# Three groups of first products ahead in the second MLP, with weight-sum parts, an x load and one sum moved

### Which function is being tuned?

```python
def _moe2_ref(x, w_tok1, w_tok2, w_ch1, w_ch2):
    xt = x.transpose(0, 2, 1)
    h = np.maximum(xt @ w_tok1, 0.0) @ w_tok2
    u = x + h.transpose(0, 2, 1)
    h2 = np.maximum(u @ w_ch1, 0.0) @ w_ch2
    return (u + h2).astype(np.float32)
```

### What was edited?

- In the second MLP, products 1 and 2 of the first two groups, and then of a third, are made ahead of product 6 of group 0 (PE, ACT and DVE orders); `first_product` has three buffers in place of two.
- On DVE, `take` of the first tile comes before the token sums' parts, `take(u2, 0)` comes later, and in every group `lo(c22)` comes before `take(c12)`.
- The high and low parts of the weight sums are made at half steps 33 to 45, before 34 to 47.
- The load of the second half of x for batch 0 of phase B is issued ahead of the last weight.
- The second of the six sums with the low part of x is on DVE in place of GpSimd, with a semaphore of its own, and the transpose of that tile comes one step earlier on PE.

```diff
@@ -67,12 +67,12 @@
 STD_AT = 42
 
 SUMS_OF_W_AT, THIRD_AT = 14, 24
-SUM_HI_AT, SUM_LO_AT = {34: 0, 38: 1, 42: 2, 46: 3}, {36: 0, 40: 1, 44: 2, 47: 3}
+SUM_HI_AT, SUM_LO_AT = {33: 0, 37: 1, 41: 2, 44: 3}, {34: 0, 38: 1, 42: 2, 45: 3}
 THIRD, SUM1, SUM2, SUM4 = range(4)
 GROUPS = NF // 2
-PRODUCTS = [(m, 0) for m in (1, 2)]
+PRODUCTS = [(m, g) for g in range(2) for m in (1, 2)]
 for _g in range(GROUPS):
-    PRODUCTS += [(m, _g + 1) for m in (1, 2) if _g + 1 < GROUPS] + [(m, _g) for m in (6, 7, 4, 5, 3)]
+    PRODUCTS += [(m, _g + 2) for m in (1, 2) if _g + 2 < GROUPS] + [(m, _g) for m in (6, 7, 4, 5, 3)]
 MADE = {2: ("c11",), 6: ("u2",), 7: ("u3",), 4: ("c21",), 5: ("c22", "u4"), 3: ("c12",)}
 TAKES = [(name, g) for m, g in PRODUCTS if m > 1 for name in MADE[m]]
 TILES = [(name, g) for name, g in TAKES if name[0] == "c"]
@@ -215,6 +215,7 @@
     assert o <= 3 * MB
     o = 3 * MB
     suml = sb("suml", [P, 4, GC], o, F32R); o += 4 * GC * 4
+    o_zh = o
     zh = sb("zh", [P, 2, DM], o, F32R); o += 2 * DM * 4
     zl = sb("zl", [P, 2, DM], o, F32R); o += 2 * DM * 4
     assert o <= 4 * MB
@@ -227,7 +228,8 @@
         (o_nh + XB + HALF * 4, o_a + 4 * MB + 3 * HALF * 4, o_u + XB + 4 * HALF * 4, o_u + XB + 5 * HALF * 4))]
     tiles = sb("tiles", [P, 4, HALF], o_a + 4 * MB)
     partial = [sb("partial0", [P, HALF], o_a + 4 * MB + 4 * HALF * 4), sb("partial1", [P, HALF], o_un)]
-    first_product = sb("first_product", [P, 2, HALF], o_un + HALF * 4)
+    first_product = [sb(f"first_product{i}", [P, HALF], at_) for i, at_ in enumerate(
+        (o_un + HALF * 4, o_un + 2 * HALF * 4, o_zh))]
     assert o_a + 4 * MB + 5 * HALF * 4 <= o_un and SPLIT_W <= 5 * HALF
 
     low_banks = [nc.alloc_psum_tensor(f"bank{i}", [P, 512], F32) for i in range(2)]
@@ -281,8 +283,8 @@
         sem, ["x2_hi", "x2_lo", "z_done", "z_hi", "z_lo", "mixed", "mixed_read", "u2_ready", "u2_transposed", "u2_hi",
               "u2_lo"])
 
-    s_sum, s_shi, s_slo, s_ur, s_t, s_thi, s_tlo, s_prod, s_first, s_take = map(
-        sem, ["weight_sum_ready", "weight_sum_hi", "weight_sum_lo", "u2_turned_copied", "token_sum_ready", "token_sum_hi",
+    s_u2d, s_sum, s_shi, s_slo, s_ur, s_t, s_thi, s_tlo, s_prod, s_first, s_take = map(
+        sem, ["u2_ready_dve", "weight_sum_ready", "weight_sum_hi", "weight_sum_lo", "u2_turned_copied", "token_sum_ready", "token_sum_hi",
               "token_sum_lo", "product_done", "first_product_copied", "product_taken"])
 
     UA = 12
@@ -543,7 +545,8 @@
             def load_x2(b, half):
                 sp.wait_ge(s_mid, MID_PRIMED + 32 * (b + 1))
                 if b:
-                    sp.wait_ge(s_u2, NC * b)
+                    sp.wait_ge(s_u2, 5 * b)
+                    sp.wait_ge(s_u2d, b)
                 elif half:
                     sp.wait_ge(s_hp, MLP * B)
                 else:
@@ -621,10 +624,10 @@
             store_mid(B - 1, 0)
             sp.wait_ge(s_slo, 1)
             load_x2(0, 0)
+            load_x2(0, 1)
             sp.wait_ge(s_mid, MID_PRIMED + 32 * (B - 1))
             sp.wait_ge(s_slo, 4)
             load_weight(NA + NB_ - 1)
-            load_x2(0, 1)
             store_mid(B - 1, 1)
             for b in range(1, B):
                 for half in range(2):
@@ -738,7 +741,7 @@
                     pool.wait_ge(s_sum, 5 if i else 4)
                 weight_lo(2 * NA + i)
             with pool.Fori(0, B) as b:
-                for t in range(NC):
+                for t in (0, 2, 3, 4, 5):
                     pool.wait_ge(s_half, b * NC + t + 1)
                     pool.tensor_tensor(u2[:, t, :], u2[:, t, :], x2l[:, t, :].bitcast(F32), ALU.add
                                        ).then_inc(s_u2, 1)
@@ -983,9 +986,9 @@
 
             def copy_first(b, g):
                 act.wait_ge(s_prod, b * len(PRODUCTS) + PRODUCTS.index((1, g)) + 1)
-                if g >= 2:
-                    act.wait_ge(s_take, b * TK + made("u2", g - 2))
-                act.activation(first_product[:, g % 2, :], product_bank(1, g), ACT.Copy).then_inc(s_first, 1)
+                if g >= 3:
+                    act.wait_ge(s_take, b * TK + made("u2", g - 3))
+                act.activation(first_product[g % 3][:, :], product_bank(1, g), ACT.Copy).then_inc(s_first, 1)
 
             def tile_hi(b, i):
                 act.wait_ge(s_take, b * TK + made(*TILES[i]))
@@ -1009,14 +1012,16 @@
                 copy_first(b, 0)
                 split_u2(b, 3)
                 split_u2(b, 4)
+                tile_hi(b, 0)
                 copy_first(b, 1)
-                tile_hi(b, 0)
                 split_u2(b, 5)
                 token_sum_hi(b, 2)
                 tile_hi(b, 1)
+                copy_first(b, 2)
                 for n in (3, 4, 1):
                     token_sum_hi(b, n)
-                for i in range(2, MLP):
+                tile_hi(b, 2)
+                for i in range(3, MLP):
                     if TILES[i][0] == "c11":
                         copy_first(b, TILES[i][1])
                     tile_hi(b, i)
@@ -1570,7 +1575,7 @@
             def take(b, name, g):
 
                 m = next(m for m, names in MADE.items() if name in names)
-                add = {"c11": first_product[:, g % 2, :], "u2": first_product[:, g % 2, :], "u3": partial[0][:, :],
+                add = {"c11": first_product[g % 3][:, :], "u2": first_product[g % 3][:, :], "u3": partial[0][:, :],
                        "c21": partial[1][:, :], "c22": partial[1][:, :], "u4": partial[0][:, :],
                        "c12": partial[0][:, :]}[name]
                 if name[0] == "c":
@@ -1612,6 +1617,10 @@
                 dve.wait_ge(s_out, b * 32 + OUT_PRIMED)
                 dve.wait_ge(s_mid, MID_PRIMED + 32 * B)
                 for t in range(NC):
+                    if t == 3:
+                        dve.wait_ge(s_half, b * NC + 2)
+                        dve.tensor_tensor(u2[:, 1, :], u2[:, 1, :], x2l[:, 1, :].bitcast(F32), ALU.add
+                                          ).then_inc(s_u2d, 1)
                     dve.wait_ge(s_mix, b * NC + t + 1)
                     dve.tensor_tensor(u2[:, t, :], bank[MIX_BANKS[t]][:, 0:DM], x2h[:, t, :].bitcast(F32), ALU.add
                                       ).then_inc(s_half, 1)
@@ -1623,38 +1632,39 @@
                     if more and i in (7, 11):
                         split_x2(b + 1, i // 11)
 
+                take(b, "c11", 0)
                 token_sums12(b, 3)
+                lo("c11", 0)
+                token_sums12(b, 4)
                 split_u2(b, 3)
-                take(b, "c11", 0)
-                token_sums12(b, 4)
-                lo("c11", 0)
                 token_sums12(b, 5)
                 take(b, "c11", 1)
-                token_sum_lo(b, 2)
                 token_sum3(b)
                 lo("c11", 1)
+                token_sum_lo(b, 2)
                 token_sum4(b)
+                split_u2(b, 4)
+                split_u2(b, 5)
+                take(b, "c11", 2)
                 token_sum_lo(b, 3)
                 token_sum_lo(b, 4)
-                take(b, "u2", 0)
-                split_u2(b, 4)
-                split_u2(b, 5)
+                lo("c11", 2)
                 token_sum_lo(b, 1)
                 for g in range(GROUPS):
                     if g:
-                        if g + 1 < GROUPS:
-                            take(b, "c11", g + 1)
+                        if g + 2 < GROUPS:
+                            take(b, "c11", g + 2)
                         lo("c12", g - 1)
-                        take(b, "u2", g)
-                        if g + 1 < GROUPS:
-                            lo("c11", g + 1)
+                    take(b, "u2", g)
+                    if g and g + 2 < GROUPS:
+                        lo("c11", g + 2)
                     take(b, "u3", g)
                     take(b, "c21", g)
                     lo("c21", g)
                     take(b, "c22", g)
                     take(b, "u4", g)
+                    lo("c22", g)
                     take(b, "c12", g)
-                    lo("c22", g)
                 lo("c12", GROUPS - 1)
                 mlp2_sum(b, 0)
                 mlp2_sum(b, 1)
@@ -1976,7 +1986,10 @@
 
                 def turn(t):
 
-                    pe.wait_ge(s_u2, b * NC + t + 1)
+                    if t == 1:
+                        pe.wait_ge(s_u2d, b + 1)
+                    else:
+                        pe.wait_ge(s_u2, b * 5 + (0, 2, 3, 4, 5).index(t) + 1)
                     for k in range(KT):
                         mm = pe.transpose(bank[2 + t][:, k * P:(k + 1) * P], u2[:, t, k * P:(k + 1) * P],
                                           ident[:, :])
@@ -1996,31 +2009,34 @@
                     mix(t, 1).then_inc(s_mix, 1)
                     if t == 3:
                         turn(0)
+                        turn(1)
                     if t == 4:
-                        turn(1)
                         turn(2)
                 pe.wait_ge(s_ulo, b * NC + 3)
```

(17 more changed lines are left out.)

### What did one profiled run look like?

How to read it: one execution, slowest core, us unless ns; L and a number is a source line. 1 busy time by engine, 2 the same in 40 slices (tenths; PEclk the granted TensorE clock), 3 DMA queues, 4 the chain that set the end, 5 groups by cost and what they waited for, 6 DMA issues and landing times.

```text
span 884.5 us, 15286 instructions
## 1 busy us (share of the span) xinstructions
PE 869.1 (98%) x5314; PEld 833.5 (94%) x5314; DVE 543.5 (61%) x1303; ACT 353.8 (40%) x899; POOL 189.5 (21%) x321
## 2 busy tenths in 40 slices
PE   9999999999999999999999989999999999999998
PEld 6789999999999999999999988999899989998997
DVE  6778876468766567675544257554755575557445
ACT  2866774336654256643224334221432133213221
POOL 4743543024331133340105402000200020002000
PEclk9999999999999999999999999999999999999999
DMA  9951220031210402200080121001100110010001
GB/s 231 308 184 40 62 61 28 24 98 51 75 26 28 120 29 62 61 28 1 1 275 2 55 89 55 1 1 54 53 0 0 53 53 0 0 53 0 0 0 54
DMA packets 15004, 51.25 MB, mean 58 GB/s; under 512 B 1488, under 2 KB 6384, under 8 KB 13008
## 3 DMA queue, kind: packets, MB, share of 16 engines
q1 hardware_dynamic: 14368, 47.35, 17.4%
q0 software_dynamic: 576, 3.15, 1.0%
HBM read 41.07 MB, written 9.44 MB: 57 GB/s over the span
## 4 chain that ended last, share of the span: by engine, by line
PE 89%; DVE 5%; ACT 3%; issue 2%; DMA 1%; DVEq 0%; POOL 0%; SPq 0%; ACTq 0%
PE bank L1670 14%; PE bank L1672 14%; PE bank L1671 14%; PE pair L1670 10%; PE pair L1671 10%; PE pair L1672 10%; PE pair L1688 4%; PE bank L1707 3%; PE bank L1716 2%; PE pair L1697 2%; PE bank L1863 1%; PE bank L1816 1%; PE bank L1677 1%; ACT tested L815 1%; PE bank L1712 1%
## 5 line engine op out<-in xcount | busy, mean ns | idle before, releaser
L993 ACT ACTIVATE hh<-tiles 128x384 fp32r<-128x384 f32 x96 | 50.4, 525 | 181.4 <-DVE tiles L1586 181.3
L1417 DVE SCALAR_TENSOR_TENSOR hl<-bank,hh 128x384 fp32r<-128x384 f32 x96 | 53.3, 555 | 112.7 <-ACT hh L911 112.6
L1670 PE MATMUL bank<-nh,w1h 128*128 128x384 f32 x288 | 101.7, 353 | 0.0
L1670 PE MATMUL pair<-w2h,hh 128*128 128x384 f32 x288 | 101.1, 351 | 0.5 <-DVE u L1300 0.5
L1672 PE MATMUL bank<-nh,w1l 128*128 128x384 f32 x288 | 96.9, 336 | 0.0
L1671 PE MATMUL bank<-nl,w1h 128*128 128x384 f32 x288 | 96.8, 336 | 0.0
L1672 PE MATMUL pair<-w2h,hl 128*128 128x384 f32 x288 | 96.8, 336 | 0.0
L1671 PE MATMUL pair<-w2l,hh 128*128 128x384 f32 x288 | 96.8, 336 | 0.0
L911 ACT ACTIVATE hh<-bank 128x384 fp32r<-128x384 f32 x96 | 46.8, 488 | 102.6 <-PE bank L1672 102.2
L743 POOL TENSOR_TENSOR u<-u,x2l 128x384 f32<-128x384 f32 x24 | 23.6, 1014 | 275.2 <-DVE u L1616 275.2
L1670 PE MATMUL pair<-w4h,hh 128*128 128x384 f32 x192 | 65.9, 343 | 2.0 <-DVE hl L1591 1.2
(11 more groups left out here) (257 smaller groups left out, 2295.6 us busy)
## 6 DMA issues: line engine op xcount, KB each, us to landing
qkap<-qka SPq DMA_DIRECT2D x15, 1011.5 KB, 7.4
vt<-v SPq DMA_DIRECT2D x16, 288.0 KB, 7.8
raw_a<-w_ch SPq DMA_DIRECT2D x6, 768.0 KB, 13.3
mid<-u SPq DMA_DIRECT2D x8, 576.0 KB, 3.0
raw_b<-w_ch SPq DMA_DIRECT2D x6, 768.0 KB, 6.2
out<-u SPq DMA_DIRECT2D x8, 576.0 KB, 2.8
xr<-mid SPq DMA_DIRECT2D x7, 576.0 KB, 4.7
raw_t<-w_tok SPq DMA_DIRECT2D x2, 768.0 KB, 4.9
```

The costliest lines, as they stand in the source:

```text
L993: act.activation(hh[:, i % 4, :], tiles[:, i % 4, :], ACT.Relu).then_inc(s_hhi, 1)
L1417: dve.scalar_tensor_tensor(out=hl[:, s % 4, :], in0=bank[s % 2][:, 0:HALF], scalar=0.0, in1=hh[:, s % 4, :].bitcast(F32), op0=ALU.max, op1 ...
L1670: pe.matmul(out_ap, wh, rh, start=first, stop=False)
```

### What were the times without the change?

| what | value |
|---|---|
| time, median of 3 runs (lowest to highest) | 886.13 us (885.86 to 886.6) |
| the profiled execution's own time | 886.38 us |
| span in the profile | 884.5 us |
| PE busy | 869.1 us (98%) |
| DVE busy | 543.5 us (61%) |
| ACT busy | 353.8 us (40%) |
| POOL busy | 189.5 us (21%) |
| granted TensorE clock | 1.0 of full speed |

### Did it help?

New time over old: 0.9956, so close to no change.

| | before | after |
|---|---|---|
| time, median (lowest to highest) | 886.1 us (lowest 885.85) | 882.18 us (881.62 to 882.76) |
| ratio after to before, 95% interval | | 0.9956 [0.9942, 0.9969] |
| span in the profile | 884.5 us | 881.0 us |
| PE busy | 869.1 us | 866.1 us |

One of the six runs before fell in the slow state (905.47 us) and is left out of the ratio.

The account below looks back on a forecast made before the run. TensorE was taken to set the time, busy 869.1 of 884.5 us, so only gaps between matmuls could change. 2 + 4 x (0.5 + 0.3 + 0.3) = 6.4 us less, 6 kept, gave 880.1 us, range 877.0 to 883.4.

Parts of the forecast that it names:

- 4.4 us for the four batches: Phase B's four batches: 4 x (0.5 + 0.3 + 0.3) us, from each second MLP's start, just before it, and its end.
- Load of x: Before batch 0 of phase B: TensorE's wait for the late second half of x nearly all goes, 2 us once.
- Start of the second MLP: First product to product 5: 18 more matmuls cover lost time, a 1 to 2 us wait reappears; 0.5 us won per batch.
- the right trade: Second MLP's start: third group adds 18 matmuls (3.1 us) for one more DVE take and low part (1.1 us).
- The sum of x on VectorE: Just before each second MLP: transposes and the low part behind them finish earlier, 0.3 us per batch.
- `lo(c22)` ahead of `take(c12)`: End of each second MLP: the low part of c22 can run 0.3 us earlier, per batch.
- The way to a slower kernel: Second MLP's start: DVE alone paces, its extra 1.1 us per batch only partly covered; 888.5 us, slower by over 0.2%: 0.03.

### Why the forecast had the direction right and the gain too large

The kernel became 3.9 us faster (886.1 to 882.18 us), where 6 us, 880.1, had been forecast. The main cause of the gain is one event: the second half of x for the first batch of phase B no longer waits behind the last part of the weight sums and the last weight's load. It wins 3.0 of the 3.5 us of span before the first product of batch 0. With only the load order and the half steps changed the kernel took 882.96 us, and with the load order alone 883.55 us. The rest of the change moves little: the three groups ahead, put into the old kernel alone, gave 886.65 us against 886.36 of the kernel before.

The forecast counted 2 us for the load and 4.4 us for the four batches. The traces show 3.0 and about 0.6. So the direction was right for a reason the forecast had, but the range was met with some luck: what the load gave beyond its term made up for a part of what the batches did not give.

- **Load of x, forecast 2 us once.** Right in kind, too small: 3.0 us. Only the shown wait of 1.54 us and its restart were counted. VectorE, held up by the low part of x, also made the low part of the next weight late, and TensorE waited a further 0.55 us before the token-mixing products; and with the earlier half steps most of the 0.57 us wait for the low part of the first weight, ahead of phase B's first matmul, went too. The half steps alone win 2.2 us and the load order alone 2.6, because the wait for x goes with either and each of the other two with one of them only.
- **Start of the second MLP, forecast 0.5 us per batch, with a wait of 1 to 2 us reappearing at the second-layer matmuls of c11 of group 2.** Right, a little too large: the wait is there, 1.08 us, and the start of a batch loses 1.77 us where it lost 2.11, so 0.35 us (0.56 in the last batch). With those matmuls behind product 7, and their low part one place earlier on VectorE, the kernel took 879.07 us.
- **What the third group ahead costs later: not in the forecast.** This is the step that failed, the claim that 18 matmuls more at the start are simply "the right trade". First products moved ahead are missing behind: group 4 has none left, the second-layer matmuls of c21 and c22 follow each other with no product between them and only product 6 before those of c12, and TensorE waits there for low parts as before only at the end of group 5. The middle of a batch went from 0.09 us lost to 0.63, 0.46, 0.44 and 0.15. With the groups ahead alone, 0.4 us gained at the start stood against 0.57 lost in the middle. With the second-layer matmuls of groups 4 and 5 spread between products, the kernel took 879.11 us, 3.1 us less than the kernel after, of which some 1.2 us come in the last batch, where VectorE's last sums can begin earlier.
- **The sum of x on VectorE, forecast 0.3 us per batch.** Wrong: back on GpSimd the kernel took 882.1 us, the same. TensorE reaches the first product through the last token-mixing products and the third tile's transpose, high part and low part, all of which the moved sum left where they were within 0.1 us.
- **`lo(c22)` ahead of `take(c12)`, forecast 0.3 us per batch.** Nearly right: 0.2 us at the end of a batch, up to 0.5 us per batch with the middle; put back, the kernel took 882.97 us, 0.8 us more by the medians. But it is no change by itself: with only one group ahead it put the 1.35 us split of the next x before a `take` that frees a bank, and the kernel took 887.37 us; with that split one tile earlier, 882.76 us.
- **The end of the kernel: not in the forecast.** The last batch wins 0.9 us on TensorE, yet the end comes 5.2 us after the last matmul's start instead of 4.2. VectorE's six last sums begin, and the first of the two output stores behind them goes out, as long after the batch's first product as before (72.5 and 74.0 us). One sum put into a hole of VectorE's list moved the store 0.5 us up and gave 881.64 us.

By the profiles the sum is: 3.0 us before batch 0's first product, 1.6 at the starts, 1.05 at the ends, 0.2 before the first products of batches 1 to 3, less 1.3 in the middles, less 0.9 behind the last matmul, which is 3.6 us against 3.5 of span. The way to a slower kernel, VectorE's whole list pacing the start of the MLP, did not come about: two changed places in the lists took 0.7 us out of it.

### What carries over to other kernels?

Work moved ahead to cover a wait is taken from where it covered another; list, for each group of a software pipeline, what stands between the dependent steps at the start, in the middle and at the end, before counting the gain. Where an engine runs in order, ask of each of its waits which later instruction was ready: exchanging the two was worth 3.1 us here, about as much as the load order, at no cost. A side job tied to a counter ("behind tile 7") moves when the order of the tiles changes, and should be named by what it must stand behind. Where one profile is compared with another, count from an event just ahead of the stretch: spans of equal kernels differed here by as much as the effects looked for.

### What did the runs show of the hardware?

Two sums on two engines disturbed each other a little. Three of GpSimd's sums took 3.28 us (529.84 on) in the kernel after while VectorE made a sum of two SBUF operands (530.72, 0.56 us); with all sums on GpSimd five took 4.88 us, so three would have taken 2.9:

```profile
529.84 3.28 POOL L746 TENSOR_TENSOR u<-u,x2l 128x384 f32<-128x384 f32 x3 [21.16 <-DVE u L1625]
530.72 0.56 DVE L1622 TENSOR_TENSOR u<-u,x2l 128x384 f32<-128x384 f32 x1
```

The GpSimd sum beside VectorE's took 1.264 us against a median of 1.016, and the same pair took 1.26 us in the next two batches; VectorE's own was not slowed there. In the last batch GpSimd's took 1.32 us and VectorE's 0.66. The Trainium skill, page "GPSIMD Engine Reference", section "1. Specifications", says that GpSimd shares its SBUF interfaces with VectorE and contends with instructions of two SBUF inputs; the trace agrees, with about 0.25 us for one such pair.

In the last batch, which stands outside the counted loop, ScalarE's and VectorE's steps follow each other faster: before VectorE's low part of the last c21 it idles 0.59 us (at 870.43) in place of 0.67 (at 604.08), and the end of the batch loses 0.13 us in place of 0.36. Whether the waits against a register's value in the loop cause it was not tried.
